# Negated rounding moved to ScalarE, accumulator readout moved to VectorE, lags one slot shorter

### What does this kernel compute?

```python
def sm(a, b):                                  # scale = 1/sqrt(128)
    s = scale * (a @ b.transpose(0, 2, 1))
    s = s - s.max(-1, keepdims=True)
    e = np.exp(s)
    return e / (e.sum(-1, keepdims=True) + 1e-09)
x = sm(q, agents) @ (sm(agents, k) @ v)        # 12480 tokens x 128, 49 agents
h = x @ w_in                                   # 128 -> 2048
P = a[0] + a[1]*h + a[2]*h*h + a[3]*h*h*h
Q = 1.0 + abs(b[0])*abs(h) + abs(b[1])*h*h
x1 = (P / (Q + 1e-06)) @ w_out                 # 2048 -> 128
r = np.maximum(x1 @ w_in2, 0.0)                # 128 -> 2048
out = (s * (r * r) + b2) @ w_out2              # 2048 -> 128, float32
```

### What was edited?

The negation with rounding (`g_neg`) goes from VectorE to ScalarE, ahead of the logarithm. Both readouts of `acc1` (rounded part and rest) go to VectorE, at the start of a slot; the copy `x1` and GpSimd's subtraction go away. The readout of `acc2` goes from ScalarE to VectorE, at the end of a slot. The lags 5, 14, 15, 16 become 4, 13, 14, 15.

```diff
-LAG_OUT1 = 5
+LAG_OUT1 = 4
 LAG_NEG = 2
-LAG_HID2 = 14
+LAG_HID2 = 13
 LAG_SQ = LAG_HID2 + 1
-LAG_OUT2 = 16
+LAG_OUT2 = 15
...
 # TensorE
                     if po == 0 and first - LAG_OUT1 >= PAIRS:
-                        pe.wait_ge(x1_hi_ready, tile(LAG_OUT1, 0))
+                        pe.wait_ge(x1_lo_ready, tile(LAG_OUT1, 0))
...
 # ScalarE
-                if runs(first, LAG_OUT1) and last_of_tile(j, LAG_OUT1):
-                    par = (j - LAG_OUT1) % BODY // PAIRS
-                    act.wait_ge(out1_done, at(1 - LAG_OUT1))
-                    if first >= LAG_OUT1 + PAIRS:
-                        act.wait_ge(x1_lo_ready, tile(LAG_OUT1, 0))
-                    nc.scalar.activation(x1[:], acc1[:, 0:TILE], ACT.Copy).then_inc(x1_ready, 1)
-                    nc.scalar.activation(x1_hi[:, par, :], acc1[:, 0:TILE], ACT.Copy).then_inc(x1_hi_ready, 1)
                 if p == Q_TURN_SLOT and next_tile:
                     q_take(tile(0, 2), 1 - parity)
+                if runs(first, LAG_NEG):
+                    act.wait_ge(g_ready, at(1 - LAG_NEG))
+                    if first >= LAG_NEG + G_BUFS:
+                        act.wait_ge(out1_done, at(1 - LAG_NEG - G_BUFS))
+                    nc.scalar.activation(g_neg[:, (j - LAG_NEG) % G_BUFS, :], ubuf[:, (j - LAG_NEG) % U_BUFS, 1, :], ACT.Copy,
+                                         scale=-1.0).then_inc(gneg_ready, 1)
...
-                if runs(first, LAG_OUT2) and last_of_tile(j, LAG_OUT2):
-                    par = (j - LAG_OUT2) % BODY // PAIRS
-                    act.wait_ge(out2_done, at(1 - LAG_OUT2))
-                    act.wait_ge(bias2_ready, 1)
-                    act.wait_ge(y_stored[par], tile(LAG_OUT2, 0) * 8 + (16 if par == 0 else 8))
-                    nc.scalar.activation(y_out[:, par, :], acc2[:, 0:TILE], ACT.Identity, scale=S2,
-                                         bias=bias2[:, 0:1]).then_inc(y_out_ready, 1)
 # VectorE
+            def round_x1(tile, j):
+                par = (j - LAG_OUT1) % BODY // PAIRS
+                dve.wait_ge(out1_done, tile(LAG_OUT1, 1) * PAIRS)
+                nc.vector.tensor_copy(x1_hi[:, par, :], acc1[:, 0:TILE]).then_inc(x1_hi_ready, 1)
+                dve.wait_ge(x1_hi_ready, tile(LAG_OUT1, 1))
+                nc.vector.tensor_tensor(x1_lo[:, par, :], acc1[:, 0:TILE], x1_hi[:, par, :].bitcast(F32),
+                                        ALU.subtract).then_inc(x1_lo_ready, 1)
...
-                if runs(first, LAG_NEG):
-                    gb = (j - LAG_NEG) % G_BUFS
-                    dve.wait_ge(g_ready, at(1 - LAG_NEG))
-                    if first >= LAG_NEG + G_BUFS:
-                        dve.wait_ge(out1_done, at(1 - LAG_NEG - G_BUFS))
-                    nc.vector.tensor_scalar(g_neg[:, gb, :], ubuf[:, (j - LAG_NEG) % U_BUFS, 1, :], -1.0, None,
-                                            ALU.mult).then_inc(gneg_ready, 1)
+                if runs(first, LAG_OUT1) and last_of_tile(j, LAG_OUT1):
+                    round_x1(tile, j)
...
+                if runs(first, LAG_OUT2) and last_of_tile(j, LAG_OUT2):
+                    par = (j - LAG_OUT2) % BODY // PAIRS
+                    dve.wait_ge(out2_done, at(1 - LAG_OUT2))
+                    dve.wait_ge(bias2_ready, 1)
+                    dve.wait_ge(y_stored[par], tile(LAG_OUT2, 0) * 8 + (16 if par == 0 else 8))
+                    nc.vector.tensor_scalar(y_out[:, par, :], acc2[:, 0:TILE], S2, bias2[:, 0:1], ALU.mult, ALU.add).then_inc(y_out_ready, 1)
 # GpSimd
-                if runs(first, LAG_OUT1) and last_of_tile(j, LAG_OUT1):
-                    par = (j - LAG_OUT1) % BODY // PAIRS
-                    pool.wait_ge(x1_ready, tile(LAG_OUT1, 1))
-                    pool.wait_ge(x1_hi_ready, tile(LAG_OUT1, 1))
-                    nc.gpsimd.tensor_tensor(x1_lo[:, par, :], x1[:], x1_hi[:, par, :].bitcast(F32), ALU.subtract).then_inc(x1_lo_ready, 1)
```

More of the change, by code:

```diff
@@ L164, in build @@
         q_att = sb("q_att", [STACK, 2, TILE], F32R)
-        x1 = sb("x1", [D, TILE])
         x1_hi = sb("x1_hi", [D, 2, TILE], F32R)
@@ L221, in build @@
         wout1_hi_ready, wout1_neg_hi_ready, wout1_neg_lo_ready = sem("wout1_hi_ready"), sem("wout1_neg_hi_ready"), sem("wout1_neg_lo_ready")
-        x1_ready, x1_hi_ready, x1_lo_ready = sem("x1_ready"), sem("x1_hi_ready"), sem("x1_lo_ready")
+        x1_hi_ready, x1_lo_ready = sem("x1_hi_ready"), sem("x1_lo_ready")
         h2_ready, relu_ready, sq_ready, out2_done = sem("h2_ready"), sem("relu_ready"), sem("sq_ready"), sem("out2_done")
```

### Where does the old version spend its time?

How to read it: one execution, slowest core, us unless ns; L and a number is a source line. 1 busy time by engine, 2 the same in 40 slices (tenths; PEclk the granted TensorE clock), 3 DMA queues, 4 the chain that set the end, 5 groups by cost and what they waited for, 6 DMA issues and landing times.

```text
span 1228.4 us, 15742 instructions
## 1 busy us (share of the span) xinstructions
PE 1185.9 (97%) x4609; PEld 807.0 (66%) x4609; DVE 1134.4 (92%) x1241; ACT 1046.0 (85%) x1227; POOL 698.3 (57%) x508
## 2 busy tenths in 40 slices
PE   7877899999999999999999999999999999999998
PEld 2766566666666666666666666666666666666665
DVE  3799999999999999999999999999999999999930
ACT  4587899898899899898898898989998988999943
POOL 0033465566566566656665565665666566566565
PEclk9988999999999999999999999999999999999999
DMA  8854333343343334333343334434343433444330
GB/s 335 326 157 107 94 93 95 99 105 90 96 104 96 92 100 100 91 101 100 88 104 96 88 96 101 99 89 103 96 104 88 104 88 96 104 104 97 93 76 16
DMA packets 68803, 132.41 MB, mean 108 GB/s; under 512 B 7784, under 2 KB 64936, under 8 KB 66856
## 3 DMA queue, kind: packets, MB, share of 16 engines
q0 software_dynamic: 29952, 51.13, 23.4%
q1 hardware_dynamic: 38824, 80.95, 17.4%
HBM read 23.42 MB, written 6.39 MB: 24 GB/s over the span
## 4 chain that ended last, share of the span: by engine, by line
DVE 46%; PE 30%; issue 20%; DMA 1%; POOL 1%; ACT 1%; DVEq 1%; ACTq 0%; SPq 0%; POOLq 0%
DVE work L812 14%; DVE work L782 14%; DVE work L794 13%; PE acc L538 10%; PE acc L480 4%; PE hid L511 2%; PE hid L512 2%; PE hid L510 2%; PE hid L464 2%; PE hid L465 2%; DVE g_neg L775 1%; PE acc L485 1%; PE acc L483 1%; PE acc L482 1%; PE acc L398 1%
## 5 line engine op out<-in xcount | busy, mean ns | idle before, releaser
L853 POOL TENSOR_TENSOR work<-work 128x960 f32<-128x960 f32 x208 | 403.6, 1942 | 175.2 <-DVE work L812 139.8
L538 PE MATMUL acc<-work,wout_sb 128*128 128x480 f32 x832 | 371.1, 569 | 9.8 <-POOL work L853 8.1
L858 POOL DMA_DIRECT2D g_lo<-g_neg x208 | 182.8, 879 | 309.4 <-DMA g_lo<-work 298.8
L631 ACT ACTIVATE work<-work 128x960 f32<-128x960 f32 x208 | 210.7, 1013 | 77.1 <-DVE work L794 76.6
L794 DVE SCALAR_TENSOR_TENSOR work<-work,coef_den 128x960 f32<-128x960 f32 x208 | 262.7, 1263 | 0.0
L812 DVE SCALAR_TENSOR_TENSOR work<-work,coef 128x960 f32<-128x960 f32 x208 | 260.9, 1254 | 1.7 <-ACT work L639 1.7
L787 DVE SCALAR_TENSOR_TENSOR work<-work,coef,hid 128x960 f32<-128x960 f32 x208 | 252.5, 1214 | 6.5
L464 PE MATMUL hid<-q_att,aw_hi 113*128 113x480 f32 x416 | 224.5, 540 | 16.8 <-DVE work L787 16.8
L782 DVE TENSOR_TENSOR work<-work,hid 128x960 f32<-128x960 f32 x208 | 238.4, 1146 | 1.8 <-ACT work L617 1.6
L636 ACT ACTIVATE work<-hid 128x960 f32<-128x960 f32 x208 | 202.3, 973 | 44.0 <-PE hid L512 44.0
L538 PEld LDWEIGHTS acc<-work,wout_sb 128*128 128x128 f32 x832 | 156.7, 189 | 116.3 <-issue 91.6
(11 more groups left out here) (102 smaller groups left out, 1133.0 us busy)
## 6 DMA issues: line engine op xcount, KB each, us to landing
g_lo<-work SPq DMA_DIRECT2D x208, 240.0 KB, 2.2
g_lo<-g_neg POOLq DMA_DIRECT2D x208, 240.0 KB, 3.2
outT<-y_out SPq DMA_DIRECT2D x26, 240.0 KB, 2.0
work<-v SPq DMA_DIRECT2D x6, 1024.0 KB, 7.0
work<-qT SPq DMA_DIRECT2D x12, 480.0 KB, 3.7
work<-kT SPq DMA_DIRECT2D x5, 1024.0 KB, 7.1
w_in_sb<-w_in SPq DMA_DIRECT2D x2, 1024.0 KB, 12.6
wout_sb<-w_out SPq DMA_DIRECT2D x2, 1024.0 KB, 9.9
```

The costliest lines, as they stand in the source:

```text
L538: mm = nc.tensor.matmul(acc2[:, 0:TILE], wout2_sb[:, 2 * po + c, :], rbuf[:, (j - LAG_OUT2) % R_BUFS, c, :], start=(po == 0 and c == 0), s ...
L631: nc.scalar.activation(q, q, ACT.Ln, scale=b1_safe, bias=DEN_BIAS).then_inc(ln_ready, 1)
L853: nc.gpsimd.tensor_tensor(r, r, r, ALU.mult).then_inc(sq_ready, 1)
```

### What were the times without the change?

| quantity | value |
|---|---|
| median of 3 runs | 1233.6 us (1231.48 to 1236.11) |
| profiled execution, its time / span | 1230.27 us / 1228.4 us |
| PE (TensorE matmul) busy | 1185.9 us, 97% |
| DVE (VectorE) busy | 1134.4 us, 92% |
| ACT (ScalarE) busy | 1046.0 us, 85% |
| POOL (GpSimd) busy | 698.3 us, 57% |
| chain that ended last | DVE 46%, PE 30%, issue 20% |

### What happened to the run time?

Run time went down by 0.64%.

| quantity | before | after |
|---|---|---|
| median | 1233.6 us (5 runs) | 1226.68 us (5 runs, 1224.02 to 1227.11) |
| ratio to before | | 0.9936, 95% interval 0.9916 to 0.9957 |
| span of the profiled execution | 1228.4 us | 1222.4 us |
| DVE busy | 1134.4 us | 1068.3 us |
| ACT busy | 1046.0 us | 1100.4 us |

The account below looks back on a forecast made before the run. VectorE and TensorE were taken to bind together. Gains of 10 us steady, 5 us in the ramp and 2 to 3 us of draining made minus 17 us at best; about 3 us charged for waits gave 1219 us, range 1205 to 1238.

Parts of the forecast that it names:

- the wall right behind VectorE: Steady part: TensorE needs 5.23 us per plain slot without a gap, VectorE 5.02; TensorE's own waits only about 8 us.
- The charge for new waits: ScalarE's rounding ahead of the logarithm, and TensorE waiting for VectorE to empty both accumulators: 0.1 us per tile, about 3 us.
- The way to the other side: Output scaling at VectorE's slot end, 0.6 us late for TensorE, plus late logarithm: 31 us lost, 1248 us; slower 0.18.
- its shown idle time: Steady part: TensorE can pass on only its idle time, about 8 us in 850, so 10 us over 208 slots.
- the relief is worth 5 us in the first slots: Ramp, where TensorE is not full: VectorE's relief gains about 0.4 us in each of 13 slots, 5 us.
- one slot less of draining: End of the kernel: draining one slot less gains 2 to 3 us.
- Readout durations: VectorE's three added passes over 480 columns per tile: about 0.6 us each plus an ordering wait, 2.0 us.

### Why the forecast had the right sign and twice the size

**The main cause.** The change has three parts. The rounding moved off VectorE alone is worth 15.4 us (1218.2 us against 1233.6). The accumulator readouts moved onto VectorE cost 13.5 us (1231.7 us against 1218.2 us, both with the old lags). The lags one slot shorter are worth 3 us alone (1230.6 us), and 5.1 us on top of the other two parts (1226.7 us against 1231.7). Together they measured 7 us (1226.7 us). The cost has one main source: the output scaling on VectorE stands behind the slot's last pass, and TensorE, which needs the accumulator back, stands still for 0.5 to 0.6 us in 23 of the 26 tiles. With the scaling one place earlier and all else as in the change the kernel took 1212.4 us, 14.3 us less.

**That TensorE is the wall right behind VectorE: right.** With the rounding alone moved TensorE was busy 999.66 of 1000 us, with the scaling earlier 1000.00, against 990.46 before.

**The charge for new waits, 0.1 us per tile: wrong, and this is the step that failed.** The wait for the output scaling measured 0.52 to 0.58 us in 23 tiles, and with what it adds to the products behind it about 14 us in all, against the 3 us charged; the kernel with the scaling one place earlier is 14.3 us faster. The other wait that the charge was meant for, the rounding ahead of the logarithm, cost next to nothing: with the rounding there and the readouts left alone, TensorE waits 0.3 us in all between 150 and 1170 us.

**The way to the other side that the forecast named: the right wait, but misread rows.** The forecast named this wait, for this reason, and held it for unlikely, although it had set VectorE's last pass 0.6 us behind the product at 622.18 us of the trace before, which it took for the one that needs the accumulator back. That product is a tile's second. ScalarE's scaling comes after the old tile's last product (611.68 us) and ahead of the new tile's first, at 616.92 us:

```profile
614.52 0.77 ACT L657 ACTIVATE y_out<-acc,bias,coef 128x480 f32<-128x480 f32 x1
...
616.92 1.77 PE L538 MATMUL acc<-work,wout_sb 128*128 128x480 f32 x4
```

VectorE's last pass of that slot (616.59 us, 1.21 long) ends at 617.80, 0.9 us after TensorE wants the accumulator, and the readout of some 0.8 us would come on top. One slot earlier, where the new lags put the scaling, the pass ends 1.1 us after (612.78 against 611.68 us). So the trace before shows the clash, and it belonged in the sum. It does not show the size: in the changed kernel VectorE's last pass ends 0.25 us before TensorE wants the accumulator (609.87 against 610.12 us), and only the scaling itself comes late. That the forecast's 0.6 us and the measured 0.58 us look alike is chance, and its price, 1.2 us per tile or 31 us, was twice the measured one.

**That TensorE can give only its shown idle time, 8 us in 850: too low.** In 1000 us it had 9.5 us idle before. But the kernel that never waits issues 3675 matmuls in that time; at its pace the 3624 of before take 1000 x 3624 / 3675 = 986 us. The slack was 14 us, half as much again as the idle shows, because modelled matmul ends cover the start of each wait: the ten waits for GpSimd's square, shown as 8.1 us, are 9.7 us from start to start, and short holds do not show at all. This error and the one above partly cancel, a higher ceiling and a much higher loss: that the total has the right sign is in part luck.

**That the relief is worth 5 us in the first slots: too high.** The kernels before and after run VectorE's third pass of an early slot at the same time (59.93 and 59.87 us). Thirteen slots on, the last pass of slot 14 starts at 136.96 us before and 135.60 us after: 1.4 us. Up to slot 6 VectorE's lead grew by the forecast 0.4 us per slot, to 2.6 us (the first pass at 84.43 us, 87.08 before). At the first pass of slot 7 it is down to 0.5 us (91.59 against 92.10): VectorE waited 2.50 us there for ScalarE's first coefficient, behind ScalarE's one-time splitting of the second layer's weights. The rows, before (lines 782 and 812) and after (776, 806):

```profile
92.10 1.15 DVE L782 TENSOR_TENSOR work<-work,hid 128x960 f32<-128x960 f32 x1
...
136.96 1.21 DVE L812 SCALAR_TENSOR_TENSOR work<-work,coef 128x960 f32<-128x960 f32 x1
```

```profile
91.59 1.16 DVE L776 TENSOR_TENSOR work<-work,hid 128x960 f32<-128x960 f32 x1 [2.50 <-ACT work L616]
...
135.60 1.22 DVE L806 SCALAR_TENSOR_TENSOR work<-work,coef 128x960 f32<-128x960 f32 x1
```

**That one slot less of draining brings 2 to 3 us: near, on the low side.** The shorter lags measured 3.0 us alone and 5.1 us with the other parts in place, and the time from TensorE's last first-layer product to the end fell by 4.4 us.

**Readout durations, 0.6 us each: nearly.** They took 0.66, 0.66 and 0.77 us. The 0.77 us of the output scaling matter only in its place behind the last pass: one place earlier the same scaling took 0.78 us and cost TensorE nothing.

**What stays open.** Whether the readout of the first accumulator on VectorE brings anything at all was not separated: no run has the rounding and the shorter lags with both readouts left on ScalarE. In the kernel with the scaling one place earlier it costs TensorE nothing between 150 and 1170 us. Nor do the runs divide the 15.4 us of the rounding between VectorE's own relief and the faster squares on GpSimd told of below.

### What carries over to other kernels?

When a readout of a single-buffered accumulator moves to another engine, look at its place in that engine's program first. On the timeline, compare the moment when the consumer wants the buffer with the end of the readout in its new place: the end of the instruction that it is put behind, plus its own length. If the second comes later, expect a wait in every tile, and put it into the sum. The trace of the kernel before shows the clash but not its size, since the change also shifts the two engines against each other: it put the last pass 0.9 us behind TensorE's product, and in the changed kernel the pass was 0.25 us ahead of it. Here a place ahead of a pass that itself waited cost nothing. When a change has several parts, time each part alone: here one part won 15 us and another gave 13 us back, and the sum of 7 us looked like a modest success. TensorE's shown idle time was too low a figure for what it could give (9.5 against 14 us in 1000); count matmuls per window, or distances from start to start, instead.

### What did the runs show that was not expected?

GpSimd's square got faster without being touched. The rows are its durations by source (least, median, most, in ns) in the kernel before, with the lags alone shortened, with the rounding alone moved, and in the changed kernel:

```profile
L853 POOL TENSOR_TENSOR work<-work x208: 1777/1997/2120, 138.3 to 1220.7; 128x960 f32<-128x960 f32 x104
```

```profile
L853 POOL TENSOR_TENSOR work<-work x208: 1778/1997/2152, 136.3 to 1219.1; 128x960 f32<-128x960 f32 x104
```

```profile
L852 POOL TENSOR_TENSOR work<-work x208: 1777/1779/2111, 140.8 to 1211.2; 128x960 f32<-128x960 f32 x104
```

```profile
L853 POOL TENSOR_TENSOR work<-work x208: 1777/1779/2100, 137.4 to 1206.4; 128x960 f32<-128x960 f32 x104
```

The median falls from 1997 to 1779 ns exactly where the rounding leaves VectorE. Before, 110 of the 186 squares between 150 and 1150 us started at most 0.1 us after such a rounding, and their median is 2.00 us, as in this plain slot:

```profile
612.81 0.41 DVE L775 TENSOR_SCALAR g_neg<-work 128x480 fp32r<-128x480 f32 x1
612.87 2.00 POOL L853 TENSOR_TENSOR work<-work 128x960 f32<-128x960 f32 x1 [0.95 <-DVE work L812]
```

The Trainium skill, SBUF — State Buffer, section "Who interferes with whom", states that VectorE and GpSimd share a pair of ports, and names `tensor_scalar` among the VectorE operations that can take it whole. The runs agree in direction; none of them isolates the port. GpSimd often had slack, 0.95 us ahead of the square shown, but TensorE did wait for a square ten times between 150 and 1170 us before (8.1 us), and not once there with the rounding moved. How much of that rounding's 15.4 us comes by the faster squares was not separated.
